# Attention scores of two chunks in one run of matmuls at every second step

**Profile.** One profiled execution on the slowest core, in us unless ns is written; L12 is line 12 of the kernel. 1 busy time (PEld: TensorE's weight loads), 2 busy tenths in 40 slices (PEclk: granted clock), 3 DMA queues, 4 the chain that ended last, 5 costly groups with the idle time before them and its releaser, 6 DMA issues.

```text
span 737.6 us, 11960 instructions
## 1 busy us (share of the span) xinstructions
PE 691.9 (94%) x4424; PEld 644.1 (87%) x4424; DVE 514.6 (70%) x604; ACT 476.5 (65%) x775; POOL 185.4 (25%) x173
## 2 busy tenths in 40 slices
PE   4999999946999999899989999999999999999994
PEld 4999889945999999888879999999999999999994
DVE  6778797847666666727786777767666777777682
ACT  2779787951666666336885776666676767766652
POOL 6446587740133323600000300020030003000202
PEclk9999999986999999999999999999999999999998
DMA  8968978426488787210010100011000101000101
GB/s 285 297 238 291 352 230 296 155 102 216 166 258 284 276 282 239 70 53 1 0 44 1 43 11 33 0 43 43 0 32 11 43 0 43 0 1 1 43 1 43
DMA packets 36815, 83.42 MB, mean 113 GB/s; under 512 B 4074, under 2 KB 19580, under 8 KB 36770
## 3 DMA queue, kind: packets, MB, share of 16 engines
q1 hardware_dynamic: 31728, 70.85, 28.8%
q0 software_dynamic: 4096, 11.77, 4.2%
q10 hardware_dynamic: 946, 0.21, 0.2%
HBM read 67.89 MB, written 15.79 MB: 113 GB/s over the span
## 4 chain that ended last, share of the span: by engine, by line
PE 81%; DVE 6%; ACT 3%; issue 3%; DMA 2%; POOL 2%; POOLq 0%; ACTq 0%; DVEq 0%; SPq 0%
PE ps_h L1858 8%; PE ps_h L1860 8%; PE ps_h L1859 8%; PE ps_y L1120 4%; PE ps_out L1876 4%; PE ps_out L1874 4%; PE ps_out L1875 4%; PE ps_out L1812 3%; PE ps_out L1814 3%; PE ps_out L1813 3%; PE ps_att L1084 3%; PE ps_h L1797 3%; PE ps_h L1799 3%; PE ps_h L1798 3%; PE ps_kv L1096 2%
## 5 line engine op out<-in xcount | busy, mean ns | idle before, releaser
L1396 POOL DMA_INDIRECT out_rows<-res,ids x24 | 35.0, 1458 | 377.4 <-ACT res L1482 332.8
L1858 PE MATMUL ps_h<-x_hi,both_hi 128*128 128x512 f32 x288 | 112.6, 391 | 0.0
L1860 PE MATMUL ps_h<-x_hi,both_lo 128*128 128x512 f32 x288 | 112.4, 390 | 0.0
L1859 PE MATMUL ps_h<-x_lo,both_hi 128*128 128x512 f32 x288 | 112.0, 389 | 0.0
L1505 ACT ACTIVATE h<-ps_h 128x512 f32<-128x512 f32 x92 | 53.7, 599 | 71.2 <-PE ps_h L1860 70.1
L1727 DVE SCALAR_TENSOR_TENSOR n<-e 128x2048 f32<-128x2048 f32 x24 | 55.0, 2291 | 40.2 <-ACT e L1509 40.2
L1723 DVE TENSOR_SCALAR e<-h 128x2048 f32<-128x2048 f32 x23 | 28.2, 1227 | 66.0 <-ACT h L1505 66.0
L1509 ACT ACTIVATE e<-e 128x2048 f32<-128x2048 f32 x24 | 46.0, 1915 | 29.3 <-DVE e L1723 29.3
L1860 PEld LDWEIGHTS ps_h<-x_hi,both_lo 128*128 128x128 f32 x288 | 54.0, 188 | 11.8
L1859 PEld LDWEIGHTS ps_h<-x_lo,both_hi 128*128 128x128 f32 x288 | 54.1, 188 | 10.6
L1858 PEld LDWEIGHTS ps_h<-x_hi,both_hi 128*128 128x128 f32 x288 | 54.1, 188 | 10.4
(11 more groups left out here) (247 smaller groups left out, 1878.4 us busy)
## 6 DMA issues: line engine op xcount, KB each, us to landing
turned_in<-in_turned_rk SPq DMA_DIRECT2D x24, 512.0 KB, 4.5
w_raw<-in_moe_w SPq DMA_DIRECT2D x8, 1536.0 KB, 8.9
w_in<-in_moe_w SPq DMA_DIRECT2D x8, 1536.0 KB, 7.0
rk_in<-in_rows_rk SPq DMA_DIRECT2D x24, 384.0 KB, 4.7
v_in<-in_rows_v SPq DMA_DIRECT2D x24, 256.0 KB, 5.9
both_raw<-in_w_pieces SPq DMA_DIRECT2D x8, 768.0 KB, 4.9
x<-sorted_rows SPq DMA_DIRECT2D x6, 772.0 KB, 4.6
sorted_rows<-y_tok SPq DMA_DIRECT2D x8, 386.0 KB, 8.2
```

Of the source, the lines that this page charges most:

```text
L1858: nc.tensor.matmul(ps_h2[f][:], win_hi[:, j, cols], x2_hi[:, j, :], start=(j == 0), stop=False)
L1859: nc.tensor.matmul(ps_h2[f][:], win_hi[:, j, cols], x2_lo[:, j, :], start=False, stop=False)
L1860: mm = nc.tensor.matmul(ps_h2[f][:], win_lo[:, j, cols], x2_hi[:, j, :], start=False, stop=(j == KT - 1))
```

**Timings so far.**

| What | Value |
|---|---|
| Median of 3 runs | 735.55 us (735.24 to 739.99) |
| Profiled execution, its own time | 739.38 us |
| Profiled execution, span | 737.6 us |
| TensorE matmul busy | 691.9 us, 94% of the span |
| VectorE busy | 514.6 us, 70% |
| ScalarE busy | 476.5 us, 65% |
| GpSimd busy | 185.4 us, 25% |
| Scores, L1084 | 384 records, 9.2 to 144.7 us |
| State on ScalarE, L1013 | x160, mean 331 ns |
| Weighted v on ScalarE, L1003 | x192, mean 321 ns |

**Task.**

```python
state = np.zeros((B, H, D, D))                      # B, H, S, D = 4, 8, 768, 48
for t in range(S):
    kt, vt, rt = (k[:, :, t], v[:, :, t], r[:, :, t])
    cur = np.einsum('bhd,bhe->bhde', u[None] * kt, vt)
    y[:, :, t] = np.einsum('bhd,bhde->bhe', rt, state + cur)
    state = w[None, :, :, None] * state + np.einsum('bhd,bhe->bhde', kt, vt)
x = y, as rows (3072, 384)
x = x + gate * (relu(x @ w1[e]) @ w2[e])            # rows with x @ w_skip > 0, one of 8 experts
g = h * tanh(softplus(h)), with h = x @ w_in        # 384 to 2048
out = g @ w_out
```

**Patch.**

`rT` gets six buffers in place of three. VectorE forms `rT` and `kT` of chunk c + 3 at step c, where it did those of chunk c + 2. TensorE does the scores of chunks c + 1 and c + 2 one after the other at odd c, and none at even c; in the first batch chunks 1, 2 and 3 are still done singly. Chunks 4 to 23 thus come in ten pairs.

```diff
+        rT = sb("rT", [P, NC, PAIRS * P])
...
-                dve.wait_ge(y_done, done(i - 3))
-                nc.vector.tensor_tensor(rT[:, c % 3, :], turned_in[:, n, 0], r_pow[:].rearrange("p q t -> p (q t)"), ALU.mult)
+                dve.wait_ge(y_done, done(i - 4))
+                nc.vector.tensor_tensor(rT[:, c, :], turned_in[:, n, 0], r_pow[:].rearrange("p q t -> p (q t)"), ALU.mult)
...
+            def decays(c, first):
+                if not first or c > 2:
+                    return (c + 3,)
+                return (c + 2,) if c < 2 else (c + 2, c + 3)
...
-                    if c + 2 < NC:
-                        decayed(b, c + 2)
-                    elif not last:
-                        decayed(b + 1, c + 2 - NC)
+                    for n in decays(c, first):
+                        if n < NC:
+                            decayed(b, n)
+                        elif not last:
+                            decayed(b + 1, n - NC)
...
+            def scored(c, first):
+                if first and c < 3:
+                    return (c + 1,)
+                return (c + 1, c + 2) if c % 2 else ()
+
             def batch(b, first, last):
                 for c in range(NC):
+                    for n in scored(c, first):
+                        if n < NC:
+                            scores(b, n)
+                        elif not last:
+                            scores(b + 1, n - NC)
                     if c + 1 < NC:
-                        scores(b, c + 1)
                         chunk_kv(b, c)
-                    elif not last:
-                        scores(b + 1, 0)
```

More of the change, by code:

```diff
@@ L100, in build @@
         att = sb("att", [P, 2, 2, PAIRS * P])
-        rT = sb("rT", [P, 3, PAIRS * P])
         scope[0].close()
@@ L266, in build @@
         LEAD = RING
+        assert LEAD >= 3 and NC == 6
         tile_sems = {}
@@ L1083, in scores @@
                         rows = slice(g * SLOT, (g + 1) * SLOT)
-                        mm = nc.tensor.matmul(ps_att[c % 2][g][:, cols], kT[rows, c % 2, cols], rT[rows, c % 3, cols],
+                        mm = nc.tensor.matmul(ps_att[c % 2][g][:, cols], kT[rows, c % 2, cols], rT[rows, c, cols],
                                               start=True, stop=True)
@@ L1104, in from_state @@
                     cols = slice(q * P, (q + 1) * P)
-                    mm = nc.tensor.matmul(ps_y[:, cols], rT[:, c % 3, cols],
+                    mm = nc.tensor.matmul(ps_y[:, cols], rT[:, c, cols],
                                           state[:, c % 2, q].rearrange("p g d -> p (g d)"),
```

**Outcome.** The kernel now needs 0.96% more time.

The kernel became slower: 745.35 us median of four (742.55 to 749.79) against 737.43 us for the kernel before in the same comparison. The ratio is 1.0096, with a 95% interval of 1.0069 to 1.0124. The profiled execution took 745.57 us, 6.2 us more than the one before, and its span is 743.8 us against 737.6 us.

A forecast was written before the change was run, and what follows sets the result against it. TensorE was taken to bound the attention from 20 to about 158 us; -3.5 (merges) + 3.3 (waits for experts) - 2.0 (waits for k) = -2.2 us, with later stages unchanged, gave 733.3 us, range 730.5 to 737.5.

The forecast's parts named there:

- the gain of a merge of two runs of scores: Attention stage, TensorE: fewer passages between full-row and half-row matmuls save 0.35 us a merge, 3.5 us for ten.
- the waits for the chosen experts: Third step of a batch: without a scores block ahead, TensorE's 0.39 us wait grows by about 1.1 us, three times: 3.3 us.
- a wait for k of 0.68 us: Step after the third: the first half of the pair covers TensorE's wait for k, three times, giving 2.0 us back.
- These three terms: Attention stage: merges -3.5 us, longer waits for the chosen experts +3.3, covered waits for k -2.0; sum -2.2 us.
- the price of the idle time: Short steps of the attention: longer TensorE waits counted at their own length, 3.3 us, with no term for the clock.
- The way to a slower time that was named: Ten short steps: r and k products and state hold TensorE about 0.7 us more each, adding 7 us: 740 us.

**Why the prediction was wrong.**

The main cause of the loss (ratio 1.0096 to the kernel before, some 7 us) is TensorE's clock. In the last of the four batches the steps without scores leave TensorE idle, for 2.53 us and later for 1.04 us with 0.74 us soon behind, and each time the granted clock falls from full speed (2.4 GHz) to half (1.2 GHz). That lengthens the matmuls behind by 1.63 us and by 4.80 us, 6.4 us in all. With these three idle stretches filled by 18 useless matmuls and nothing else changed, the clock stayed full up to the end of the attention, and the kernel took 739.11 us against 738.39 us for the kernel before (ratio 1.0002). With a wait of 2.33 us put into the kernel before, with no paired scores, the clock fell too, and the kernel took 743.5 us. The Trainium skill, "TensorE: Matmul & The Clock Gate", section "What's actually happening", says that half speed is the engine's default and that activity lifts it. Both runs agree with it.

That the span grew by nearly the same, 6.2 us, is in part chance: the traced execution of the kernel before lost 2.5 us to slow blocks near 20 us, which the other did not have. Without this start the attention took 8.8 us more: the 6.4 us of the clock, and 2.4 us by which new waits outweighed what the merges saved.

Point by point:

- The prediction put the gain of a merge of two runs of scores at 0.35 us, between 0.25 and 0.45 us. Right: the trace after the change has 0.40 us, 4.0 us for ten.
- It had the waits for the chosen experts grow by 1.1 us in each of three batches, 3.3 us. The mechanism was right, the size of the sum was too small, and the 0.39 us to which it was added had been seen in one batch alone: the waits grew from 0.39 us in all to 0.96 + 1.21 + 2.53 = 4.70 us, by 4.3 us. The longest was under-sized. In that batch the chosen experts were ready 8.1 us after the start of the kv product of the second step, and 6.3 us after it in the kernel before. Two small operations of VectorE took 1.46 and 0.96 us there, and 0.16 and 0.21 us before; each ended within 0.1 us of a GpSimd operation beside it, and whether that held them was not tried.
- It took 2.0 us back for a wait for k of 0.68 us, three times. Over-sized: the row read for it was one batch's. From 20 us on, the trace of the kernel before has this wait in the third batch alone, so 0.7 us came back against it. Other executions differ: with only a wait added in the last batch, the kernel before waited for k four times ahead of it, 2.3 us together. But with nothing changed but VectorE multiplying r and k one step ahead, which took these waits away, the kernel was no faster (738.38 against 738.79 us).
- These three terms, as measured, give -4.0 + 4.3 - 0.7 = -0.4 us, where the prediction had -2.2 us. With the wait of 1.04 us in the last batch's short fifth step, which the prediction did not have, the sum is +0.6 us. The 2.4 us of the trace are more, mostly by shorter waits (for the decayed k, 1.4 us after and 1.0 us before), a first pair of 2.32 us in place of 1.98, and some 0.16 us of overlap between blocks that each wait takes away. The kernel with the filled idle time, in which the steps are the same and the clock holds, is no faster than before (ratio 1.0002), which agrees with a sum near zero.
- The step that failed is the price of the idle time. The prediction added each longer wait at its own length and let the matmuls behind it run as before; the clock behind an idle stretch was put at nothing, without a reason. It is the largest term, 6.4 us, and turned the forecast of a small gain into a loss.
- The way to a slower time that was named, 0.7 us more waiting in each of ten short steps, adding 7 us, did not happen. Five of the ten short steps ran without a wait; the other five waited 6.7 us together, 4.7 us of it for the logits and the chosen experts, and what the pairs saved stands against that. That earlier work of VectorE alone made no difference (738.38 against 738.79 us, ratio 1.0006). That its 7 us are close to the measured loss is chance.

Two things stay open. With the last batch's scores done one chunk a step, the median was back (739.11 us, ratio 1.0003), yet the profiled execution (740.14 us) waited 1.76 us there and ran at half clock for some 10 us behind it. Its shorter executions had a higher mean clock (0.983 and 0.985 at 733.7 us, 0.974 in the profiled one), which suggests that the fall does not come each time; this was not traced. And why the same short steps of the earlier batches, with waits of 0.96 and 1.21 us, left the clock at full was not tried.

**What to carry to other kernels.**

When a change empties part of a step on the busiest engine, price the idle stretch twice: its length, and the matmuls behind it at half the clock; here the second was the larger. A saving read from steady steps must be checked in the steps that are not steady, where another engine has extra work (here the third of each six). A wait read from one period of one trace need not be there in the others, nor in the next execution, so look at all of them before it is multiplied. And when two traces are compared, look for the block where a lead begins before it is put down to the change.

**What the runs showed of the hardware.**

- The clock fell behind idle stretches of TensorE of 2.53, 2.33 and 1.76 us, and once right after one of 1.04 us, but not behind waits of 1.21 and 0.96 us in earlier batches. The length of the wait alone did not decide it.
- Half speed outlasted the idle time: the 4 us behind the wait of 2.53 us had a clock of 0.58, and from 151 to 166 us it was 0.50, though TensorE worked without a gap from 153.1 to 161.4 us of it.
- Eighteen matmuls whose result nobody reads, put into waits, made the kernel after the change faster: from 1.0096 to 1.0002 of the kernel before.
- The start of the attention had blocks of double length from 20 to 24 us in some executions and not in others, with the same instructions: 2.5 us between two traces. With VectorE's new order alone the granted clock read 0.50 there; in the kernel before it read 1.00, though its blocks were as long, so the length of a block is the surer sign.
- A run of score matmuls in the half-row form between full-row ones costs 0.40 us beyond its matmuls, in three places: 0.10 us in the block ahead, 0.20 in itself, 0.10 in the block behind.
